# Layer 2's second product as seven products of forms over groups of four chunk pairs

## What was changed

Layer 2's second product is also written as seven products of forms (Winograd's form of Strassen's scheme). The block product is over groups of four units: the quarters are two halves of the tokens and two chunks of a pair on one side, two chunks and two halves of the output features on the other. Each of the seven products adds up over the four units of a group in PSUM; then VectorE adds it into the output tile in SBUF. The forms of the gated values are sums made in place by GpSimd, with highs split off by ScalarE and lows by VectorE. `output2` of a group runs between the first products of the next four units, 28 steps for 28 products; the first group has none beside it and the last runs alone. The weight forms of the second product are made by GpSimd in layer 1 (64 parts instead of 48), and loaded in blocks of 1 MB through a ring of four, for each group again; before, they were loaded once and stayed. Four of the steps that make the next span's x forms go from VectorE to GpSimd, with five of the seven lows. The first product's seven come in another order, over three PSUM banks instead of two.

```diff
-PRODUCTS = (A11, S2, A12, S3, A22, S1, S4)
-B11, T2, B21, T3, T4, T1, B22 = range(7)
+PRODUCTS = (A11, S2, A12, S3, S1, A22, S4)
+B11, T2, B21, T3, T1, T4, B22 = range(7)
 NPROD = len(PRODUCTS)
-BANK_OF = (0, 1, 0, 1, 1, 0, 0)
-ADDED = (False, False, True, False, True, False, True)
+BANK_OF = (0, 1, 0, 1, 2, 1, 2)
+ADDED = (False, False, True, False, False, True, True)
 FILL = (0, 2, 2, 3, 3, 3, 11)
-LAST = ((0, 0), (1, 0), (0, 1), (1, 1), (2, 0), (2, 1), (3, 0), (3, 1))
-PARTS = ((A11, A12), (A22, S1), (S2, S3), (S4,), (), ())
-NPART = len(PARTS) * PAIRS
+GROUP = 4
+STAGES = UNITS2 // GROUP
+SLOTS = GROUP * NPROD
+HALVES = 2 * NPROD
+HI_RING = 3
+WO_RING = 4
+ORDER = ((A11, 0), (A12, 2), (S2, 0), (S3, 1), (S1, 1), (S4, 3), (A22, 2))
+IN_R = (False, True, False, False, True, True, False)
+AFRESH = (True, True, False, False, True, False, False)
+BEFORE = (6, 5, 0, 2, 1, 4, 3)
+TARGET = ((0, 0), (0, 0), (0, 1), (1, 1), (1, 1), (0, 1), (1, 0))
+TOUCHED = (1, 0, 5, 4, 3, 2, 6)
+SUM_OF = {2: (2, 4), 3: (1, 3), 4: (7, 8), 6: (5, 6)}
+SUMS = 8
+GATED = (0, 3, 2, 1)
+POOL_LOWS = (1, 2, 3, 4, 5)
+PARTS = ((A11, A12), (A22, S1), (S2, S3), (S4,))
+NPART = 2 * len(PARTS) * PAIRS
 FREE = (NTILES - 1) * NF
-PART_AT = [AGAIN + m if AGAIN + m < FREE else FREE + (m - FREE + AGAIN) // 2 for m in range(NPART)]
+EARLY = (FREE - AGAIN) * 5 // 4
+PART_AT = [AGAIN + 4 * m // 5 if m < EARLY else FREE + (m - EARLY) // 2 for m in range(NPART)]
...
+            def load_pair(j):
                 sp.wait_ge(s_w, len(SPLITS))
-                if j:
-                    sp.wait_ge(s_part, len(PARTS) * (j - 1) + 4)
-                sp.dma_start(w_raw[:, :, 0:DM],
-                             w_chunks[NF + 2 * j:NF + 2 * j + 2, :, 0:DM].rearrange("i p c -> p i c")).then_inc(s_rin, 16)
-            def load_out(j):
-                sp.wait_ge(s_w, len(SPLITS))
-                if j:
-                    sp.wait_ge(s_part, len(PARTS) * j)
-                sp.dma_start(w_raw[:, :, DM:CW],
-                             w_chunks[NF + 2 * j:NF + 2 * j + 2, :, DM:CW].rearrange("i p c -> p i c")).then_inc(s_rout, 16)
+                if j >= 2:
+                    sp.wait_ge(s_part, len(PARTS) * (j - 1))
+                a, c = (0, 2 * j) if j < PAIRS else (DM, 2 * (j - PAIRS))
+                sp.dma_start(w_raw[:, :, DM * (j % 2):DM * (j % 2) + DM],
+                             w_chunks[NF + c:NF + c + 2, :, a:a + DM].rearrange("i p c -> p i c")).then_inc(s_rin[j % 2], 16)
...
+            def load_output(k, f):
+                r = NPROD * k + f
+                if r < WO_RING:
+                    part_stored(sp, NPART - 1)
+                    part_stored(sp, NPART - 2)
+                    sp.wait_ge(s_y, NCHUNK)
+                else:
+                    sp.wait_ge(s_bc, 2 * (r - WO_RING + 1))
+                j, a = GROUP * (k % 2), 2 * QUART * ORDER[f][0]
+                sp.dma_start(w_out[:, r % WO_RING, :, :, :].rearrange("p j a c -> p j (a c)").bitcast(F32),
+                             o_split[j:j + GROUP, :, a:a + 2 * QUART].rearrange("j p c -> p j c")).then_inc(s_wo[r % WO_RING], 16)
...
+            for slot in range(1, SLOTS * (STAGES + 1) + 1):
+                n, i = divmod(slot - 1, NPROD)
+                if n + 1 < UNITS2:
+                    load_form(n + 1, PRODUCTS[i])
+                r, wait = divmod(slot - SLOTS + 4 * (WO_RING - 1), 4)
+                if not wait and 0 <= r < NPROD * STAGES:
+                    load_output(*divmod(r, NPROD))
...
+            def sum3(k, d):
+                pool.wait_ge(s_ga, 4 * (GROUP * k + 2 * d + 2))
+                nc.gpsimd.tensor_tensor(g_duo(k, 1, d), g_duo(k, 3, d), g_duo(k, 1, d), ALU.subtract).then_inc(s_bs, 1)
+            def sum2(k, d):
+                pool.wait_ge(s_bs, SUMS * k + (1, 3)[d])
+                pool.wait_ge(s_bl, HALVES * k + d + 1)
+                nc.gpsimd.tensor_tensor(g_duo(k, 0, d), g_duo(k, 0, d), g_duo(k, 1, d), ALU.add).then_inc(s_bs, 1)
+            def sum4(k, d):
+                pool.wait_ge(s_bs, SUMS * k + (2, 4)[d])
+                pool.wait_ge(s_bl, HALVES * k + 2 + d + 1)
+                nc.gpsimd.tensor_tensor(g_duo(k, 2, d), g_duo(k, 2, d), g_duo(k, 0, d), ALU.subtract).then_inc(s_bs, 1)
+            def sum1(k, d):
+                pool.wait_ge(s_bl, HALVES * k + 6 + d + 1)
+                nc.gpsimd.tensor_tensor(g_duo(k, 1, d), g_duo(k, 3, d), g_duo(k, 0, d), ALU.subtract).then_inc(s_bs, 1)
+            def add_form(u, i):
+                f = (T3, T1, T2, T4)[i]
+                if i == 0:
+                    pool.wait_ge(s_ea, 2 * NTILES)
+                    pool.wait_ge(s_ed, 2 * NTILES)
+                    for x in range(NPROD):
+                        form_split(pool, u - 1, x)
+                else:
+                    pool.wait_ge(s_tf, 4 * u + i)
+                a, b = summands(u, f)
+                nc.gpsimd.tensor_tensor(t_form(u, f), a, b, ALU.subtract).then_inc(s_tf, 1)
+            def form_low(u, i):
+                pool.wait_ge(s_fh, NPROD * u + i + 1)
+                nc.gpsimd.tensor_tensor(x_form[:, i, 1, :, :], t_form(u, i), x_form[:, i, 0, :, :].bitcast(F32),
+                                        ALU.subtract).then_inc(s_fp, 1)
...
+            for k in range(STAGES):
+                sum3(k, 0)
+                u = (k + 1) // 2
+                if k % 2 and u < SPAN:
+                    for i in POOL_LOWS:
+                        form_low(u, i)
+                sum2(k, 0)
+                sum3(k, 1)
+                sum2(k, 1)
+                sum4(k, 0)
+                sum4(k, 1)
+                sum1(k, 0)
+                sum1(k, 1)
+                if k % 2 == 0 and u + 1 < SPAN:
+                    for i in range(4):
+                        add_form(u + 1, i)
...
                 u, j = divmod(n, PAIRS)
                 f = PRODUCTS[i]
                 if j == 0:
-                    pe.wait_ge(s_fl, NPROD * u + i + 1)
+                    form_split(pe, u, i)
                 pe.wait_ge(s_wf[f], 16 * (n + 1))
                 if i == 0 and n:
-                    pe.wait_ge(s_u, 5 * n)
+                    pe.wait_ge(s_ga, 4 * n - 3)
                 if i == 1 and n == 0:
                     pe.wait_ge(s_g, NCHUNK - 1)
+                if i == 1 and n:
+                    pe.wait_ge(s_u, 5 * n - 1)
                 if i == 2:
                     pe.wait_ge(s_u1, n + 1)
                 if i == 3:
                     pe.wait_ge(s_u, 5 * n + 1)
-                if i == 4:
+                if i == 4 and n:
+                    pe.wait_ge(s_u, 5 * n)
+                if i == 5:
                     pe.wait_ge(s_u, 5 * n + 2)
-                if i == 5:
-                    pe.wait_ge(s_ga, 4 * n + 1)
                 if i == 6:
-                    pe.wait_ge(s_u, 5 * n + 4)
+                    pe.wait_ge(s_u, 5 * n + 3)
                 dst = bank_h[BANK_OF[i]]
                 for k in range(2):
                     hi, lo = (w_form[:, f, x, P * k:P * k + P] for x in range(2))
                                             skip_group_check=True)
                 last.then_inc(s_pr, 1)
...
-            def output2(n, i):
-                u, j = divmod(n, PAIRS)
-                k, rest = divmod(i, 6)
-                h, part = divmod(rest, 3)
-                c = 2 * j + h
-                if i == 0:
-                    pe.wait_ge(s_ol, 4 * n + 4)
-                    if u == 0:
-                        pe.wait_ge(s_wo[c], 16)
-                        pe.wait_ge(s_wo[c + 1], 16)
-                    if n == 0:
+            def output2(k, s):
+                f, rest = divmod(s, 4)
+                d, b = divmod(rest, 2)
+                r = NPROD * k + f
+                half = HALVES * k + 2 * f + d
+                if d == 0:
+                    if b == 0:
+                        pe.wait_ge(s_wo[r % WO_RING], 16 * (r // WO_RING + 1))
+                    if r < 2:
                         pe.wait_ge(s_ea, 2 * NTILES)
                         pe.wait_ge(s_ed, 2 * NTILES)
-                    elif j == 0:
-                        pe.wait_ge(s_ya, NK * u)
-                        pe.wait_ge(s_yd, 2 * u)
-                lhs = w_out[:, place_of(c), int(part == 0), P * k:P * k + P]
-                rhs = (o_hi, o_hi, o_lo)[part][n % 2]
-                begin, end = j == 0 and rest == 0, j == PAIRS - 1 and rest == 5
-                nc.tensor.matmul(y_main(k), lhs, rhs[:, h, 0:512], start=begin, stop=end, skip_group_check=True)
-                last = nc.tensor.matmul(y_more(k), lhs, rhs[:, h, 512:WIDE], start=begin and k % 2 == 0, stop=end,
-                                        skip_group_check=True)
-                if rest == 5:
-                    last.then_inc(s_oy, 1)
-            def last_outputs():
-                n = UNITS2 - 1
-                pe.wait_ge(s_ol, 4 * n + 4)
-                for i, (k, more) in enumerate(LAST):
-                    if i == len(LAST) - 1:
```

(151 more changed lines are left out.)

288 lines of the change are left out of this document (93 added, 195 removed).

## The program it belongs to

```python
def _moe_ref(x, w_in, w_out):            # layer 1
    h = x @ w_in                         # 2304x512 @ 512x2048
    g = h * (1.0 / (1.0 + np.exp(-h)))
    return (g @ w_out).astype(np.float32)

def _moe2_ref(x, w_in, w_out):           # layer 2, the one changed
    h = x @ w_in
    g = h * (1.0 / (1.0 + np.exp(-1.702 * h)))
    return (g @ w_out).astype(np.float32)
```

## Where the time went without the edit

| | us |
|---|---|
| time, median of 3 runs (lowest to highest) | 937.57 (937.51 to 938.42) |
| the profiled execution's own time | 938.14 |
| its span | 936.3 |
| TensorE matmul busy | 927.7 (99%) |
| TensorE weight load busy | 800.2 (85%) |
| VectorE busy | 524.0 (56%) |
| ScalarE busy | 387.0 (41%) |
| GpSimd busy | 298.8 (32%) |
| mean granted TensorE clock | 0.998 |

### One profiled run, no edit

One profiled execution on the slowest core, in us unless ns is written; L12 is line 12 of the kernel. 1 busy time (PEld: TensorE's weight loads), 2 busy tenths in 40 slices (PEclk: granted clock), 3 DMA queues, 4 the chain that ended last, 5 costly groups with the idle time before them and its releaser, 6 DMA issues.

```text
span 936.3 us, 14742 instructions
## 1 busy us (share of the span) xinstructions
PE 927.7 (99%) x5448; PEld 800.2 (85%) x5448; DVE 524.0 (56%) x1130; ACT 387.0 (41%) x860; POOL 298.8 (32%) x408
## 2 busy tenths in 40 slices
PE   8999999999999999999999999999999999999998
PEld 7888877787777877787788889999999999999997
DVE  5776756676556566575445334545654545644443
ACT  5777634454344435453223333323432323432322
POOL 6899338653554446445727000000000000000000
PEclk9999999999999999999999999999999999999999
DMA  8555686894888755887448976434453434453431
GB/s 254 163 151 175 194 302 182 250 344 144 255 260 294 217 173 179 290 267 251 149 169 288 395 251 210 125 113 124 113 190 107 131 107 130 117 178 111 126 100 68
DMA packets 60775, 179.10 MB, mean 191 GB/s; under 512 B 7072, under 2 KB 8608, under 8 KB 54816
## 3 DMA queue, kind: packets, MB, share of 16 engines
q1 hardware_dynamic: 60272, 177.50, 59.9%
q10 hardware_dynamic: 432, 0.66, 0.2%
HBM read 130.02 MB, written 44.56 MB: 186 GB/s over the span
## 4 chain that ended last, share of the span: by engine, by line
PE 90%; DVE 1%; ACT 1%; POOL 0%; issue 0%; POOLq 0%; ACTq 0%
PE ps_y L982 20%; PE ps_y L1040 13%; PE ps_a L1041 7%; PE ps_h L965 7%; PE ps_h L967 6%; PE ps_h L966 6%; PE ps_a L944 4%; PE ps_a L1013 4%; PE ps_a L932 4%; PE ps_a L1016 3%; PE ps_a L1015 3%; PE ps_h L1013 3%; PE ps_h L1016 3%; PE ps_h L1015 3%; PE ps_a L914 1%; PE ps_a L912 1%
## 5 line engine op out<-in xcount | busy, mean ns | idle before, releaser
L982 PE MATMUL ps_y<-g_hi,w_hl 128*128 128x512 f32 (+1 forms) x640 | 189.2, 378 | 0.0
L1040 PE MATMUL ps_y<-o_hi,w_out 128*128 128x512 f32 x368 | 139.9, 391 | 0.0
L982 PEld LDWEIGHTS ps_y<-g_hi,w_hl 128*128 128x128 f32 x640 | 112.0, 189 | 16.3
L982 PE MATMUL ps_y<-g_lo,w_hl 128*128 128x512 f32 (+1 forms) x320 | 118.3, 370 | 0.0
L1176 ACT ACTIVATE g_f<-ps_h 128x512 f32<-128x512 f32 (+1 forms) x71 | 40.9, 576 | 180.2 <-PE ps_h L967 179.9
L965 PE MATMUL ps_h<-x_hi,w_hl 128*128 128x512 f32 (+1 forms) x284 | 111.5, 393 | 0.2 <-DVE x_lo L1351 0.2
L1403 DVE SCALAR_TENSOR_TENSOR g_f<-g_f,ps_h 128x512 f32<-128x512 f32 x63 | 43.3, 688 | 118.2 <-ACT g_f L1176 117.9
L967 PE MATMUL ps_h<-x_lo,w_hl 128*128 128x512 f32 (+1 forms) x284 | 107.6, 379 | 0.0
L966 PE MATMUL ps_h<-x_hi,w_hl 128*128 128x512 f32 (+1 forms) x284 | 107.2, 378 | 0.0
L1041 PE MATMUL ps_a<-o_hi,w_out 128*128 128x256 f32 x368 | 103.0, 280 | 0.0
L1157 ACT ACTIVATE p_sb<-ps_a,nmax 128x512 f32<-128x512 f32 (+4 forms) x128 | 72.4, 573 | 67.1 <-DVE nmax L1367 66.1
(11 more groups left out here) (161 smaller groups left out, 1915.3 us busy)
## 6 DMA issues: line engine op xcount, KB each, us to landing
w_form<-f_split SPq DMA_DIRECT2D x168, 256.0 KB, 2.7
w_hl<-w_split SPq DMA_DIRECT2D x30, 1024.0 KB, 7.2
w_raw<-w_chunks SPq DMA_DIRECT2D x42, 512.0 KB, 5.6
w_split<-w_hl SPq DMA_DIRECT2D x16, 1024.0 KB, 7.8
f_split<-stage SPq DMA_DIRECT2D x24, 512.0 KB, 5.7
o_split<-stage SPq DMA_DIRECT2D x16, 512.0 KB, 4.3
w_out<-o_split SPq DMA_DIRECT2D x16, 512.0 KB, 6.8
k_raw<-kT SPq DMA_DIRECT2D x28, 288.0 KB, 6.5
```

The costliest lines, as they stand in the source:

```text
L982: last = nc.tensor.matmul(bank_y(t, k), lhs, rhs, start=(part == 0 and f == 0 and (t > 0 or k % 2 == 0)), stop=(part == 2 and f == NF - 1) ...
L1040: nc.tensor.matmul(y_main(k), lhs, rhs[:, h, 0:512], start=begin, stop=end, skip_group_check=True)
```

## Forecast, written ahead of the run

TensorE was taken to bound the kernel in layer 2: 937.6 - 25 for fewer columns + 1.5 for layer 2's edges and loads + 2 for the end of layer 1 = 916 us, range 911 to 927.

## On the chip

Slower: a run takes 1.3% more time than it did.

The changed kernel takes 950.02 us (median of 6 runs, 946.69 to 954.76) against 938.08 us (6 runs, 937.51 to 938.99): ratio 1.0131, 95% interval 1.0114 to 1.0148. It was to take 916 us. The new runs also spread over 8 us, the old ones over 1.5. The three longest (952.0 to 954.8 us) had a mean granted clock of 0.980 to 0.986, the three shortest 0.989 to 0.991.

A forecast was written before the change was run, and what follows sets the result against it.

The forecast's parts named there:

- The saving itself: Layer 2's second product: 442,368 columns become 387,072, one eighth less; 55,296 at 0.45 ns take 25 us off TensorE.
- GpSimd's eight sums per group fit easily. Both stay below TensorE.: Layer 2: VectorE works some 10 us of 14.6 per unit, GpSimd's sums fit, so neither holds TensorE back.
- The term of 1.5 us: Layer 2: 1.5 us allowed for the first four units, overlapping form and 1 MB output loads, and the last group alone.
- the size at the end of layer 1: End of layer 1: late parts in SyncE's queue can hold back the last weights; 2 us allowed.
- that pace: Last tile of layer 1: GpSimd's parts at 3.5 us each, 19 instead of 12, ending near 540 us.
- The DMA share of 0.87: End of layer 1: DMA at 0.87, set beside the pace of 3.5 us per part.
- The way to slower that was named: End of layer 1: late parts hold SyncE's queue, last weight loads and first forms come 30 us late, 942 us; slower 0.08.

## Looking back

### Why the prediction was wrong

**The saving itself was right.** The forecast took one eighth of the second product's columns off TensorE, 55,296 columns at 0.45 ns, 25 us. A unit of the middle of layer 2 did go from 15.6 to 14.56 us with TensorE busy throughout. With late weight loads on ScalarE's queue, GpSimd's instructions cut in two and spaced, and shorter block loads, the kernel takes 915.9 us, 23 us less than before.

**The main cause of the outcome.** The change brought two new losses on TensorE of together 34 us, which ate the 25 us and 9 more (12 in the median, whose executions had a lower granted clock than the profiled one). One, of 15.5 us, is in layer 1: GpSimd's 64 parts came later than SyncE was to store them, and the weight loads stood behind these stores in the same queue. With ten weight loads and seven form loads on ScalarE's queue instead, bytes and work unchanged, the kernel took 935.1 us instead of 950.0. The other, of 18 us, is in layer 2: GpSimd's new instructions of 128x768 (1.85 us each) hold up the VectorE instructions with two SBUF inputs that meet them, and TensorE stands still behind VectorE. With these instructions cut in two the kernel took 919.1 instead of 935.1 us, and 934.8 instead of 950.0 us without the other queue.

**The first failed step: "GpSimd's eight sums per group fit easily. Both stay below TensorE."** It counted busy time for each engine by itself and allowed 1.5 us. By busy time GpSimd's work did fit: 2.65 of 14.56 us in a middle unit, 132.8 of 378.7 us over layer 2. But beside it VectorE's gate from SBUF took up to 2.19 us instead of 0.55, its low 2.59 instead of 0.95, and its sums from PSUM 0.55 as ever. VectorE did not stay below TensorE: from 629 to 644 us it was busy for 14.32 of 15 us and TensorE for 12.05. The four long waits for VectorE (1.9 to 3.0 us each) all lie at the turns of the spans, where the diff moves work on the next span's x forms to GpSimd, in runs of four and five instructions. The forecast did not count this work at all. With it back on VectorE the kernel took 940.3 instead of 950.0 us; with only the four differences held apart, 925.4 instead of 935.1 us. Giving the eight sums to VectorE as well gained no more (925.7 instead of 935.1 us); what they cost by themselves on GpSimd was not tried.

That GpSimd's instructions are the cause, and not VectorE's own waits or layout, is shown in the kernel before: four such differences per unit, on columns that nothing reads and with nothing waiting for them, brought it from 938.2 to 979.5 us, and cut in halves to 948.1. The term of 1.5 us should have been 18: 11.4 us of waiting for VectorE, 2.7 us for form loads, and about 4 us because TensorE ran for a while at the lower level of its clock, 1.2 GHz (granted 0.50 from 672.3 to 675.7 us and from 767.9 to 771.3 us, each time right behind a stall). Its busy time in layer 2 shows these 4 us: 361.7 us, against 357.9 for the same products in the kernel of 915.9 us.

**The second failed step: the size at the end of layer 1.** The mechanism was named: late parts in SyncE's queue hold back the last weights. Its price was put at 2 us, its worst at 30. It was 15.5. The parts were to end near 540 us at 3.5 us each; they ended at 553.5 us, at 4.3 us each besides one wait of 16.4 us. The step that failed is that pace, and what a late part then costs. GpSimd's own work for a part hardly changed: 35.6 us for the 12 parts of the last tile before (3.0 each), 59.6 us for 19 now (3.1 each). What grew is its waiting for stores besides the one long wait: 3.8 us before, 17.5 now. (The DMA share of 0.87 that the forecast set beside the pace was that of 500 to 550 us; from 455 to 515 us it was 0.56.) There are only two buffers: SyncE waits for GpSimd's part (60.0 us from 455 to 570 us) and GpSimd for SyncE's store (41.1 us over the span for the second product's parts). In the kernel before SyncE also waited 35.0 us for parts, and TensorE never for weights; here TensorE waited four times, 11.0 us in all, and ran at 1.2 GHz (granted 0.50) from 525.6 to 529.0 us and from 549.5 to 552.9 us, right behind two of these waits. At half the pace that is 3.4 us more, so 14.4 of the 15.5 us are accounted for.

**The way to slower that was named** was this one, with its time of 942 us for 30 us of delay. Alone it would not have made the kernel slower: with GpSimd's instructions cut in two and the delay left in, it took 934.8 us. It came out slower by a delay of half that size together with the collisions, which were not among the rivals.

**What stays open.** How the last 3 us, from 919.1 to 915.9, divide between shorter block loads and spaced differences. Moving the block loads later by one block did not shorten the wait for the forms (2.2 us against 2.3). The spread of the changed kernel, 8 us, goes with the granted clock (0.980 to 0.986 in the three longest executions, 0.989 to 0.991 in the three shortest), but only one execution was profiled; it shrinks to 1.3 us where both losses are gone.

### What to carry to other kernels

Before moving work to GpSimd, list VectorE's instructions with two SBUF inputs on the chain to TensorE, and add to each up to the length of one GpSimd instruction; then keep those short and apart. Cutting them in two cost GpSimd 10% and gave the kernel 16 us. And do not put a load that the busiest engine needs soon behind a store that waits for a slow producer: taking 17 such loads out of that queue gave 15 us here.

### What the runs showed of the hardware

- A GpSimd difference of 128x768 f32 takes 1.85 us, of 128x384 1.02 us. In the changed kernel from 600 to 900 us, VectorE's gate of 128x384 from SBUF took 1.81 us on the mean where it met a GpSimd instruction (11 cases, up to 2.19) against 0.55 where it did not (49 cases); with one input in PSUM it was 0.55 both ways. GpSimd's own instructions took up to 2.57 us where they met VectorE's. The Trainium skill, "SBUF — State Buffer", section "SBUF: two separate sides", calls the pair of ports an exclusive lock and no sharing of bandwidth; that cutting GpSimd's instructions took the unused sums from 979.5 to 948.1 us agrees with a lock by the instruction.
- GpSimd work that nothing waits for is not free: 92 unused differences of 128x768 cost the kernel before 41 us, 0.45 us each, though VectorE was still idle for 5 of 15.6 us in a unit. Cut in two, the same columns cost 9 us.
- A stall of TensorE can cost more than its length. In the changed kernel four stalls of 1.8 to 3.8 us (ending at 524.9, 548.6, 671.4 and 767.0 us) were directly followed by a stretch at 1.2 GHz (granted 0.50); others of 1.9 to 3.4 us (ending at 541.1, 557.9, 643.3 and 796.7 us) were not. With GpSimd's instructions cut in two no stall in layer 2 was over 1.4 us, and the mean granted clock was 1.000.
